# Halved query blocks, 192 keys and 16 sinks each, in the banded attention of a fused fp32 attention and two-layer kernel on one core

### What does this kernel compute?

```python
scores = scale * np.matmul(q, k.transpose(0, 1, 3, 2))
rel = pos[:, None] - pos[None, :]
keep = (pos[None, :] < n_sink) | ((rel >= 0) & (rel < window))      # n_sink 4, window 128
scores = np.where(keep, scores, -1e9)
a = np.exp(scores - scores.max(-1, keepdims=True))
a = a / (a.sum(-1, keepdims=True) + 1e-9)
x = np.matmul(a, v)                          # then tokens x 512
h = np.maximum(x @ w_in, 0); y = (h * h) @ w_out          # 512 -> 2048 -> 512
h = y @ w_in2; solu = h * softmax(h); out = layer_norm(solu) * g @ w_out2     # 512 -> 1024 -> 512
```

### Which lines change?

Each late block of 128 query rows is treated as two halves of 64 rows. Half h sees 192 neighbouring keys (64h to 64h+191 of the two blocks) and 16 sinks, so a late block's row has 208 columns for 272. Score matmuls are issued for one half and one head at a time (64 rows of contraction, 64 of output); for odd blocks the 208 columns come from three runs of keys, for even blocks from one, and blocks 0 and 1 are issued in halves too. Two late blocks' scores share a bank, so a pair has three pieces. Each late block is turned in two overlapping chunks of 128 columns, one at either end of the 208. The columns between the 64 of keys and the 16 of sinks fall into chunks that mix keys and sinks, and the values for these are loaded into mixed tiles `v_mix`, in which the rows in no use are zeroed once. The sink tile, its gathering and its transposes go. The output banks are cut 512 and 256 columns for 384 and 384, with a semaphore count for each.

```diff
@@ -15,10 +15,13 @@
 LATE = QB - 2
 SINK_PARTS = LATE
 SINK_ROWS = SINK_PARTS * SINK_CAP
-PIECES = [[0, 1], [2], [3], [4], [5]]
-GROUPS = [[0], [1, 2], [3, 4]]
+PIECES = [[0, 1], [2, 3], [4, 5]]
+GROUPS = [[0], [1], [2]]
 NP, NG = len(PIECES), len(GROUPS)
-BAND_WIDTH = [P, 2 * P] + LATE * [BAND]
+HQ = P // 2
+ROW_BAND = P + HQ + SINK_CAP
+TAIL = ROW_BAND - P
+BAND_WIDTH = [P, 2 * P] + LATE * [ROW_BAND]
 BAND_AT = [sum(BAND_WIDTH[:i]) for i in range(QB)]
 ALL_BANDS = sum(BAND_WIDTH)
 DC = D_MODEL // P
...
@@ -94,20 +97,18 @@
     k_sb = att.take("k_sb", [P, 2, QB // 2, BAND])
     mask_first = att.take("mask_first", [P, P])
     mask_second = att.take("mask_second", [P, 2 * P])
-    mask_even = att.take("mask_even", [P, BAND])
-    mask_odd = att.take("mask_odd", [P, BAND])
+    mask_late = att.take("mask_late", [P, ROW_BAND])
     distance = att.take("distance", [P, 2 * P])
     key_index = att.take("key_index", [P, 2 * P])
     keep_a = att.take("keep_a", [P, 2 * P])
     keep_b = att.take("keep_b", [P, 2 * P])
     v_sb = att.take("v_sb", [P, 2, 2, QB, HEAD_DIM])
     keep_sinks = att.take("keep_sinks", [P, SINK_CAP])
-    v_sinks = att.take("v_sinks", [P, 2, LATE, P])
+    v_mix = att.take("v_mix", [P, 2, 2, 2, LATE, HEAD_DIM])
     probs_at = att.at
     probs = att.take("probs", [P, 2, 2, ALL_BANDS])
-    pt_sb = att.take("pt_sb", [P, QB, 512])
+    pt_sb = att.take("pt_sb", [P, NG, 8, 2, HQ])
     probs_end = att.at
-    sink_probs = att.take("sink_probs", [P, 2, 2, LATE, SINK_CAP])
     neg_max = att.take("neg_max", [P, 2, 2, QB])
     row_sum = att.take("row_sum", [P, 2, 2, QB])
     row_den = att.take("row_den", [P, 2, 2, QB])
...
@@ -279,30 +280,17 @@
     SUM_OF = [(2, 0, 0, 0), (4, 2, 0, 1), (5, 1, 1, 1), (6, 3, 1, 0)]
     E_HOME = [0, 2, 1, 3]
-    def prev_at(i):
-
-        return BAND_AT[i]
-
-    def own_at(i):
-
-        return BAND_AT[i] + (0 if i == 0 else P + SINK_CAP * (i >= 2 and i % 2 == 0))
-
-    def sink_at(i):
-        return BAND_AT[i] + (P if i % 2 == 0 else 2 * P)
-
-
-    HALF = SEQ // 2
+    XW = 512
+    X_WIDTH = [XW, SEQ - XW]
     gen_ps = ps[:, S_BANK:S_BANK + 2, :].rearrange("p a b -> p (a b)")[:, 0:SEQ]
     gen_pt_ps = ps[:, PT_BANK:PT_BANK + 2, :].rearrange("p a b -> p (a b)")[:, 0:SEQ]
-    HQ = P // 2
-
     def turned_part(m, h):
-        chunks = 8 if m < NG - 1 else 7
-        src = ps[:, PT_BANK + h, 0:HQ * chunks].rearrange("p (g q) -> p g q", q=HQ)
-        dst = pt_sb[:, :, :].rearrange("p n (g h q) -> p (n g) h q", g=4, h=2)[:, 8 * m:8 * m + chunks, h, :]
+        chunks = 6 if m == 0 else 8
+        src = ps[:, PT_BANK + h, 0:HQ * chunks].rearrange("p (c q) -> p c q", q=HQ)
+        dst = pt_sb[:, m, 0:chunks, h if m == 0 else 1 - h, :]
         return dst, src
     def score_bank(g, u):
...
@@ -431,8 +419,8 @@
     def x_rows(p, part, half):
-        start = (p // DC) * SEQ + HALF * half
-        return part[:, p % DC, start:start + HALF]
+        start = (p // DC) * SEQ + XW * half
+        return part[:, p % DC, start:start + X_WIDTH[half]]
     block = nc.Block()
...
@@ -452,12 +440,13 @@
                 for u in range(2):
                     sp.dma_start(v_sb[:, b, u, :, :], v[2 * p + u, :, 0:QB, :]).then_inc(v_in[b], 16)
                 if p < 2:
-                    sp.wait_ge(sinks_zero, 1)
+                    sp.wait_ge(mix_zero, 1)
                 for u in range(2):
-                    for i in range(LATE):
-                        rows = HEAD_DIM * u + SINK_CAP * i
-                        sp.dma_start(v_sinks[rows:rows + SINK_CAP, b, i, HEAD_DIM * u:HEAD_DIM * (u + 1)],
-                                     v[2 * p + u, SINK_CAP * i:SINK_CAP * (i + 1), QB, :]).then_inc(v_in[b], 16)
+                    sinks = v[2 * p + u, 0:SINK_ROWS, QB, :].rearrange("(i s) d -> s i d", i=LATE)
+                    sp.dma_start(v_mix[P - TAIL:HQ, b, u, 0, :, :], sinks).then_inc(v_in[b], 16)
+                    sp.dma_start(v_mix[HQ:P, b, u, 0, :, :], v[2 * p + u, 0:HQ, 2:QB, :]).then_inc(v_in[b], 16)
+                    sp.dma_start(v_mix[0:HQ, b, u, 1, :, :], v[2 * p + u, HQ:P, 1:QB - 1, :]).then_inc(v_in[b], 16)
+                    sp.dma_start(v_mix[HQ:TAIL, b, u, 1, :, :], sinks).then_inc(v_in[b], 16)
             def load_first_qk():
...
@@ -572,35 +561,23 @@
             def banded_attention():
                 pool.wait_ge(setup, 6)
-                band_mask(mask_even[:, 0:P], keep_b[:, 0:P])
-                band_mask(mask_even[:, P:P + SINK_CAP], keep_sinks[:, :])
-                band_mask(mask_even[:, P + SINK_CAP:], keep_b[:, P:2 * P])
-                band_mask(mask_odd[:, 0:2 * P], keep_b[:, :])
-                band_mask(mask_odd[:, 2 * P:], keep_sinks[:, :])
-
-                def over_sums(rows, inv):
-
-                    return pool.tensor_tensor(rows, rows, inv.to_broadcast(list(rows.shape)), ALU.mult)
+                pool.wait_ge(mix_zero, 1)
+                for h in range(2):
+                    rows = slice(HQ * h, HQ * (h + 1))
+                    prev, own = P - HQ * h, HQ + HQ * h
+                    wait(pool, band_masks, 3 * h)
+                    band_mask(mask_late[rows, 0:prev], keep_b[rows, HQ * h:P])
+                    pool.wait_ge(band_masks, 3 * h + 1)
+                    band_mask(mask_late[rows, prev:prev + SINK_CAP], keep_sinks[rows, :])
+                    pool.wait_ge(band_masks, 3 * h + 2)
+                    band_mask(mask_late[rows, prev + SINK_CAP:], keep_b[rows, P:P + own])
+                pool.wait_ge(band_masks, 6)
                 def scale_block(p, i):
-                    b = p % 2
-                    if i % 2 == 1 or i == 0:
-                        rows = probs[:, b, :, BAND_AT[i]:BAND_AT[i] + (P if i == 0 else 2 * P)]
-                        over_sums(rows, row_inv[:, b, :, i:i + 1]).then_inc(probs_ready, 1)
-                    else:
-                        around = probs[:, b, :, BAND_AT[i]:BAND_AT[i] + 2 * (P + SINK_CAP)]
-                        rows = around.rearrange("p u (a k) -> p u a k", a=2)[:, :, :, 0:P]
-                        over_sums(rows, row_inv[:, b, :, i:i + 1].unsqueeze(3)).then_inc(probs_ready, 1)
-
-                def gather_sinks(p):
-
-                    b = p % 2
-                    for i in range(2, QB):
-                        rows = probs[:, b, :, sink_at(i):sink_at(i) + SINK_CAP]
-                        inv = row_inv[:, b, :, i:i + 1].to_broadcast([P, 2, SINK_CAP])
-                        last = pool.tensor_tensor(sink_probs[:, b, :, i - 2, :], rows, inv, ALU.mult)
-                    last.then_inc(probs_ready, 1)
+                    rows = probs[:, p % 2, :, BAND_AT[i]:BAND_AT[i] + BAND_WIDTH[i]]
+                    inv = row_inv[:, p % 2, :, i:i + 1].to_broadcast(list(rows.shape))
+                    pool.tensor_tensor(rows, rows, inv, ALU.mult).then_inc(probs_ready, 1)
                 for p in range(PAIRS):
                     for k in range(NG):
...
@@ -674,11 +650,10 @@
                 dst, src = turned_part(m, 0)
                 nc.scalar.activation(dst, src, ACT.Copy).then_inc(pt_low, 1)
-            def x_high(p):
-
-                act.wait_ge(pv_done, p + 1)
-                for half in range(2):
-                    nc.scalar.activation(x_rows(p, x_hi, half), ps[:, X_BANK + half, 0:HALF], ACT.Copy).then_inc(x_hi_done, 1)
+            def x_high(p, half):
+
+                act.wait_ge(pv_done, 2 * p + half + 1)
+                nc.scalar.activation(x_rows(p, x_hi, half), ps[:, X_BANK + half, 0:X_WIDTH[half]], ACT.Copy).then_inc(x_hi_done, 1)
             def banded_attention():
                 for i in range(QB):
...
@@ -689,7 +664,9 @@
                         if p < LAST:
                             exp_block(p + 1, 2 * m)
                         if m == 0 and p > 0:
-                            x_high(p - 1)
+                            x_high(p - 1, 1)
+                        if m == 2:
+                            x_high(p, 0)
                         if p < LAST:
                             exp_block(p + 1, 2 * m + 1)
                     if p == 0:
...
@@ -1017,9 +994,9 @@
                         if p == 0 and i < 2:
                             dve.wait_ge(masks_ready, i + 1)
                         if p == 0 and i == 2:
-                            dve.wait_ge(band_masks, 5)
+                            dve.wait_ge(band_masks, 6)
                         start = BAND_AT[i] - BAND_AT[PIECES[n][0]]
-                        mask = [mask_first, mask_second][i] if i < 2 else [mask_even, mask_odd][i % 2]
+                        mask = [mask_first, mask_second, mask_late][min(i, 2)]
                         for u in range(2):
                             last = dve.tensor_tensor_reduce(
                                 out=probs[:, b, u, BAND_AT[i]:BAND_AT[i] + BAND_WIDTH[i]],
...
@@ -1059,17 +1035,20 @@
                     for m in range(NG):
                         if p < LAST:
                             mask_group(p + 1, m)
```

(140 more changed lines are left out.)

### Where does the old version spend its time?

One profiled execution on the slowest core, in us unless ns is written; L12 is line 12 of the kernel. 1 busy time (PEld: TensorE's weight loads), 2 busy tenths in 40 slices (PEclk: granted clock), 3 DMA queues, 4 the chain that ended last, 5 costly groups with the idle time before them and its releaser, 6 DMA issues.

```text
span 474.5 us, 7447 instructions
## 1 busy us (share of the span) xinstructions
PE 461.9 (97%) x2658; PEld 371.7 (78%) x2658; DVE 330.1 (70%) x790; ACT 297.8 (63%) x624; POOL 97.1 (20%) x126
## 2 busy tenths in 40 slices
PE   7899998999999999999999999999999999999997
PEld 4666775788888887888888888888888888888885
DVE  6888886355577866667665666997669595858471
ACT  4989996545776437667675668765365646554541
POOL 3776776003431000000000200043203030000000
PEclk9999999999999999999999999999999999999999
DMA  6666674320000100110111153430000101000011
GB/s 206 220 210 223 207 278 153 132 110 0 0 1 22 44 23 22 46 44 24 45 28 40 44 161 111 118 94 28 1 0 0 46 0 46 22 24 22 24 44 44
DMA packets 17141, 34.50 MB, mean 73 GB/s; under 512 B 3920, under 2 KB 6224, under 8 KB 16976
## 3 DMA queue, kind: packets, MB, share of 16 engines
q1 hardware_dynamic: 17104, 34.03, 21.8%
HBM read 30.87 MB, written 3.15 MB: 72 GB/s over the span
## 4 chain that ended last, share of the span: by engine, by line
PE 87%; DVE 6%; ACT 3%; issue 1%; DMA 1%; POOL 1%; SPq 0%
PE ps L1602 28%; PE ps L1652 16%; PE ps L1678 13%; PE ps L1626 10%; PE ps L1584 9%; PE ps L1512 3%; PE ps L1467 3%; PE ps L1476 2%; PE ps L1661 2%; DVE probs L1024 2%; PE ps L1522 1%; ACT probs L666 1%; DMA k_sb<-in_k_t 1%; POOL probs L583 1%; DVE expo L1380 1%
## 5 line engine op out<-in xcount | busy, mean ns | idle before, releaser
L1602 PE MATMUL ps<-act_hi,w_out_hi 128*128 128x512 f32 x192 | 74.7, 389 | 0.0
L1602 PE MATMUL ps<-act_hi,w_out_lo 128*128 128x512 f32 x192 | 74.7, 389 | 0.0
L1602 PE MATMUL ps<-act_lo,w_out_hi 128*128 128x512 f32 x192 | 74.7, 389 | 0.0
L666 ACT ACTIVATE probs<-probs,neg_max 128x272 f32<-128x272 f32 (+2 forms) x96 | 46.7, 490 | 6.5 <-DVE neg_max L1024 6.5
L583 POOL TENSOR_TENSOR probs<-probs,row_inv 128x512 f32<-128x512 f32 (+1 forms) x48 | 45.7, 973 | 21.7 <-DVE row_inv L1037 21.7
L813 ACT ACTIVATE e_snaps_home<-e_snaps_home 128x512 f32<-128x512 f32 x32 | 20.1, 628 | 35.4 <-DVE e_snaps_home L1253 35.4
L1602 PEld LDWEIGHTS ps<-act_hi,w_out_hi 128*128 128x128 f32 x192 | 36.0, 188 | 7.6
L1602 PEld LDWEIGHTS ps<-act_lo,w_out_hi 128*128 128x128 f32 x192 | 36.0, 188 | 7.5
L1602 PEld LDWEIGHTS ps<-act_hi,w_out_lo 128*128 128x128 f32 x192 | 36.0, 188 | 7.4
L1678 PE MATMUL ps<-w_out_hi,ln_hi 128*128 128x512 f32 x96 | 38.3, 399 | 0.1
L1678 PE MATMUL ps<-w_out_hi,ln_lo_sb 128*128 128x512 f32 x96 | 37.5, 391 | 0.0
(11 more groups left out here) (196 smaller groups left out, 1202.2 us busy)
## 6 DMA issues: line engine op xcount, KB each, us to landing
w_out_ring<-in_w_out SPq DMA_DIRECT2D x32, 256.0 KB, 2.7
w_in_raw<-in_w_in SPq DMA_DIRECT2D x12, 512.0 KB, 3.8
w_out_raw<-in_w_out SPq DMA_DIRECT2D x8, 512.0 KB, 4.5
v_sb<-in_v SPq DMA_DIRECT2D x16, 192.0 KB, 3.5
out<-out_sb SPq DMA_DIRECT2D x12, 256.0 KB, 2.0
k_sb<-in_k_t SPq DMA_DIRECT2D x7, 408.0 KB, 6.0
q_sb<-in_q_t SPq DMA_DIRECT2D x7, 384.0 KB, 5.0
w_out_raw<-in_w_out SPq DMA_DIRECT2D x1, 2048.0 KB, 8.5
```

The lines of the kernel that those rows point to most:

```text
L666: last = nc.scalar.activation(probs[:, b, u, cols], probs[:, b, u, cols], ACT.Exp, scale=-1.0, bias=neg_max[:, b, u, i:i + 1], accum_out=r ...
L1602: last = mm(ps[:, Y_BANK[t] + c, :], w[slot][:, c * P:(c + 1) * P], a[slot], start=(first and m == 0), stop=(final and m == 2), skip_group ...
```

### What were the times without the change?

| what | value |
|---|---|
| time, median of 3 runs | 476.32 us (475.52 to 476.45) |
| the profiled execution's own time | 476.31 us |
| its span in the trace | 474.5 us |
| TensorE busy | 461.9 us (97%), 2658 matmul records |
| VectorE busy | 330.1 us (70%) |
| ScalarE busy | 297.8 us (63%) |
| GpSimd busy | 97.1 us (20%) |
| granted TensorE clock, mean | 1.0 |
| bytes moved | 34.50 MB |

### What happened to the run time?

Run time went up by 0.8%.

| | before | after |
|---|---|---|
| time, median of 7 runs | 476.32 us | 479.86 us (479.2 to 482.64) |
| ratio to before, 95% interval | | 1.008 (1.0057 to 1.0103) |
| span of the profiled execution | 474.5 us | 477.6 us |
| first matmul of the first `project` starts at | 94.12 us | 97.20 us |
| TensorE idle from 8 us to there | 5.78 us | 12.63 us |

The kernel became slower by 0.8%. The last four rows add up the stretch from 8 us to the first matmul of the first layer's second product (`project`), where all attention is done. Idle time is what is missing from TensorE's busy time in windows of one microsecond, lost work is a window's busy time times one minus its granted clock. The start of that product moved by 3.08 us, the span by 3.1: all of the change's effect lies ahead of it. And that effect is two large terms of opposite sign.

What follows compares the result with a forecast made beforehand. TensorE was taken to bound the banded attention, busy 51.06 of 54.00 us. Per pair, values -1.0, scores +0.5, break +0.3 and shorter waits -0.1 made -0.3 us, -2.4 in all: 474.0 us, 80% between 466 and 486.

Steps and rivals of the forecast that it cites:

- the loads: Banded attention: extra transfers of values, about 330 KB a pair for 33, add little at a DMA share of 0.64.
- The value products: Value products of a pair on TensorE: 2,816 streamed columns for 3,840, 2.77 us for 3.77, so -1.0 us.
- The score products: A pair's scores on TensorE: four quadrants overlap, short matmuls are bound by issue, 3.6 us for 3.10, +0.5 us.
- The rival of the forecast: Scores: only two quadrants overlap, 5.1 us, +2.0 for +0.5, +1.2 a pair, 486 us; slower had chance 0.45.
- The break for the new shape: Between scores and transposes on TensorE: some 0.1 us three times a pair, +0.3 us.
- The sum on TensorE: All terms of a pair in banded attention: -0.3 us a pair, -2.4 us in all.
- shorter waits on other engines: Shorter masks, exponentials, scaling and split wait give back at most 0.49 us a pair; taken as -0.1.

### Why was the prediction wrong?

It forecast 474.0 us, a little faster; 479.86 us was measured, slower by 0.8%. That lies inside its range of 466 to 486 us, but not by its reasoning: it gave slower a chance of 0.45 for a cause that didn't happen.

**The main cause.** All loads are issued by SyncE, one at a time. With the change a pair's 14 issues take SyncE 8.2 to 8.3 us, the eight transfers of mixed values at least 4.46 us of it, while TensorE needs only 8.0 us a pair (8.95 before). So k, the first weights and the last weights came late: TensorE was idle 6.85 us more ahead of the layers and lost 2.80 us to half clock, against 6.57 us less work, which makes the 3.1 us. With the same bytes in two transfers a pair for eight the changed kernel took 472.84 us, 7.0 us less; with those and the other values cut into 18 transfers a pair for four, again at the same bytes, it took 512.14 us.

**The step that failed: the loads.** The forecast held that a microsecond won on TensorE per pair is won eight times, and dismissed the transfers of values, 330 KB a pair for 33, by a DMA share of 0.64. The share of busy DMA engines says nothing of the engine that issues. SyncE's own queue had to be read. Between 40 and 59 us of the kernel before it needed 7.3 to 7.7 us a pair and waited 1.3 to 1.8 us for value products. The change took 0.94 us off the pair and made the eight sink or mixed issues 0.8 us longer (at least 4.46 us for 3.67), at the same number of issues; that used up what SyncE had to spare. The last weight load waits besides for the one before it to land, 5.2 us (4.0 before). Bytes alone are a small part: 524 KB of mixed values a pair for 328, in the same two transfers, took 1.6 us more (471.51 for 469.93), and that isn't clear of noise.

**The value products: right in kind.** A pair's 3.77 us was to become 2.77 by the rate per streamed column; it became 2.94, 1.04 ns a column for 0.98.

**The score products: right that four quadrants overlap, mis-sized in the cost of short matmuls.** The 3.10 us of a pair was to become 3.6; it became 3.27. The 3.6 can't be worked out from what it names: 80 records at 54 ns make 4.3 us, and half of the present rate per column 2.6. Halving the scores alone in the kernel before, twice the matmuls and twice the columns, took 476.38 us for 476.94 beside it. The rival of the forecast, two quadrants only and 486 us, didn't happen. This is what the Trainium skill says in "TensorE: Matmul & The Clock Gate", Part 3: Packing small matmuls, that tiles by row and column compose; this case's rows agree, with eight 64 by 64 matmuls of 272 columns in 1.08 us and four 64 by 128 ones in 1.12.

**The break for the new shape: not there.** A pause of 0.3 us a pair between scores and transposes was charged, 0.1 us three times, from an excess of the 1.12 us that a late group of scores (two blocks, 1,088 columns) takes over the column rate. By the first group's rate (0.86 us for 768) it would take 1.22 us, so the numbers that it names show no excess. In the kernel with halved scores alone the transposes and the gaps ahead of them took 2.24 us a pair for 2.08; in the changed kernel the transposes take 1.82 us for 1.85, and the 0.23 us of gaps are gone.

**The sum on TensorE: three times too small.** -0.3 us a pair was forecast, -0.94 measured (8.95 to 8.01). With that alone the kernel would have been some 7 us faster. The forecast charged 0.3 us too much for the scores, 0.3 for the break, and 0.2 too little for the values, and for shorter waits on other engines it took off 0.1 us, where 0.2 us of gaps went.

**A second cost at the start.** ScalarE and VectorE split the first weights into high and low parts behind the first pair, for 1.15 and 1.3 us, and TensorE stands 3.35 us there, 0.65 before. The weights landed late, at 24.7 us, but that is the smaller part: with the values in two transfers the split came in time, at 21.1 us, and TensorE still stood 2.61 us. Moving that split to the last pair gained 2.1 us in the kernel before, 2.2 us in the kernel after and 2.9 us with the values in two transfers, the last two between different chips. So most of what the move gains isn't the change's own, but the stall hides part of the change's gain: with both repaired, the changed kernel takes 469.93 us, against 474.25 for the kernel before with the same move, on another chip; by the ratios to the kernel before, 0.9857 and 0.9958, that is 1.0%. The design of the change is worth some 4 to 5 us; the way its values are loaded cost 7 to 8.

**What stays open.** How the 7.0 us of the loading divide into waits for k, for weights and the clock wasn't taken apart, since they follow from each other. The part that bytes play in the length of an issue wasn't separated from the number of runs that it describes. In most pairs from 40 us on some issue took 0.9 to 1.5 us for 0.6 at the most, in the kernel before too (eight sink-value issues took 4.5 to 4.9 us for 3.67 there); why isn't known. And the idle 2.03 us in the middle of transposes, in the profile of the version with two transfers, has no cause shown; that profile has the DMA engines busy at 0.74 to 1.0 around it, so bytes may play a part there.

### What carries over to other kernels?

When a change shortens the period of a pipelined stage, compare the new period with that of the engine that issues the loads, issue by issue in its timeline, before looking at DMA share or bytes; an issuer that waits for nobody, as SyncE from 38.5 to 64 us here, sets when the loads come. Where it is close, lay data out so that few transfers bring what many did. Here two for eight won 7 us, another order of the issues only moved the wait (480.25 us), and GpSimd, made to issue them, paid for it itself (489.73 us). A stage with slack hides one-off work such as a weight split, and a faster stage shows it: move such work to where the engines stand idle.

### What did the hardware show that I hadn't expected?

- The time of an issue on SyncE isn't fixed: 0.43 us for 64 runs of 256 B, 0.47 and 0.60 us for 64 rows of 1 KB, 0.25 to 0.29 us for one row, and the same unchanged transfer took 0.59 us behind a long one and 0.33 us behind a short one.
- Halving matmuls to 64 by 64 was free or nearly so: 1.08 us for twice the columns that took 1.12 us whole, with at most 0.16 us a pair more for the transposes behind.
- A stall of 2.6 us ended in half clock in one kernel (mixed values in two transfers: idle to 25.58 us, clock 0.50 from 26 to 29 us) and not in another (long mixed transfers cut to one row: idle to 26.61 us, clock 1.00 throughout). Idle stretches of 1.07 us at the start did both too (half clock from 16 to 19 us with all 128 rows of a mixed tile loaded and the weights split later, full clock with 80 rows). The Trainium skill, in "TensorE: Matmul & The Clock Gate", HAM oscillation, has the clock fall behind a wait for a load. Here it fell behind a wait for a split on ScalarE and VectorE, and the same length of wait did both; some 1.6 us of work hung on it.
